# Attention jobs in pairs between the products, one of each pair's results in a lent bank, and the second product in two halves

**Trace summary.** The page is one execution under the profiler, slowest core; times in us unless marked ns, Lnnn a source line. Parts: engine busy times, 40 slices in busy tenths (PEclk is TensorE's granted clock), DMA queues, the critical chain, the costliest instruction groups (busy, mean ns, idle before and its releaser), DMA issues.

```text
span 1019.1 us, 24417 instructions
## 1 busy us (share of the span) xinstructions
PE 970.8 (95%) x10472; PEld 801.1 (79%) x10472; DVE 728.9 (72%) x1122; ACT 515.9 (51%) x848; POOL 333.5 (33%) x417
## 2 busy tenths in 40 slices
PE   4778899999999999999999999999999999999998
PEld 3676678778877778787788887888888888888897
DVE  4978775778587768755744676777868878688775
ACT  3564564563456355435644545545555455454543
POOL 2079458802950692088000596100100001001000
PEclk9769899999999999999999999999999999999999
DMA  9313123102110310011003421000101102010011
GB/s 206 65 33 96 32 49 64 48 5 43 37 48 17 57 39 17 18 34 48 13 5 95 158 90 62 1 1 9 54 1 30 34 2 61 1 26 7 1 32 31
DMA packets 110682, 42.55 MB, mean 42 GB/s; under 512 B 89040, under 2 KB 105936, under 8 KB 110576
## 3 DMA queue, kind: packets, MB, share of 16 engines
q1 hardware_dynamic: 105984, 39.73, 15.6%
q10 hardware_dynamic: 4592, 1.28, 0.6%
HBM read 31.56 MB, written 9.44 MB: 40 GB/s over the span
## 4 chain that ended last, share of the span: by engine, by line
PE 77%; DVE 11%; POOL 5%; ACT 4%; issue 2%; DMA 0%; SPq 0%; DVEq 0%; POOLq 0%
PE wide L1622 8%; PE wide L1624 7%; PE wide L1623 7%; PE wide L1646 6%; PE wide L1648 6%; PE wide L1647 6%; PE bank L1646 5%; PE bank L1648 4%; PE bank L1647 4%; PE bank L1624 4%; PE bank L1623 4%; PE bank L1622 4%; POOL inv L532 3%; POOL blk L529 2%; DVE g_lo L1199 2%
## 5 line engine op out<-in xcount | busy, mean ns | idle before, releaser
L1622 PE MATMUL wide<-x_hi,wi_hi 128*128 128x512 f32 x408 | 166.8, 409 | 0.9 <-DVE x_lo L983 0.9
L1199 DVE TENSOR_TENSOR g_lo<-tmp,g_hi 128x512 fp32r<-128x512 f32 x192 | 155.2, 808 | 6.6
L1623 PE MATMUL wide<-x_lo,wi_hi 128*128 128x512 f32 x408 | 159.8, 392 | 0.0
L1624 PE MATMUL wide<-x_hi,wi_lo 128*128 128x512 f32 x408 | 159.6, 391 | 0.0
L848 ACT ACTIVATE tmp<-wide 128x512 f32<-128x512 f32 x88 | 52.6, 598 | 196.2 <-PE wide L1624 195.9
L1190 DVE SCALAR_TENSOR_TENSOR tmp<-wide,tmp 128x512 f32<-128x512 f32 x88 | 60.6, 689 | 120.2 <-ACT tmp L852 119.9
L532 POOL TENSOR_TENSOR inv<-inv,blk 128x31 f32<-128x31 f32 (+15 forms) x155 | 119.4, 770 | 12.2
L1646 PE MATMUL wide<-g_hi,wo_hi 128*128 128x512 f32 x304 | 119.1, 392 | 0.0
L1648 PE MATMUL wide<-g_hi,wo_lo 128*128 128x512 f32 x304 | 119.0, 391 | 0.0
L1647 PE MATMUL wide<-g_lo,wo_hi 128*128 128x512 f32 x304 | 118.9, 391 | 0.0
L569 POOL TENSOR_TENSOR x_lo<-x_raw,x_hi 128x1536 fp32r<-128x1536 f32 x6 | 23.1, 3856 | 270.4 <-ACT x_hi L601 270.4
(11 more groups left out here) (181 smaller groups left out, 1869.4 us busy)
## 6 DMA issues: line engine op xcount, KB each, us to landing
stage<-in_moe_w_in SPq DMA_DIRECT2D x32, 192.0 KB, 3.1
stage<-in_moe_w_out SPq DMA_DIRECT2D x8, 768.0 KB, 4.9
qn<-in_q SPq DMA_DIRECT2D x24, 192.0 KB, 3.6
x_t<-x_res SPq DMA_DIRECT2D x6, 768.0 KB, 3.7
x_raw<-x_t SPq DMA_DIRECT2D x6, 768.0 KB, 4.9
res_v<-in_v SPq DMA_DIRECT2D x22, 192.0 KB, 3.7
out_x<-res SPq DMA_DIRECT2D x160, 24.0 KB, 1.5
kn<-in_k SPq DMA_DIRECT2D x32, 96.0 KB, 3.1
```

The lines of the kernel that those rows point to most:

```text
L1199: nc.vector.tensor_tensor(lo, g, hi.bitcast(FP32), ALU.subtract).then_inc(g_ready, 1)
L1622: mm(dst, wi_hi[:, ft, kt, :], hi[:, kt, :], start=(kt == 0), stop=False)
L1623: mm(dst, wi_hi[:, ft, kt, :], lo[:, kt, :], start=False, stop=False)
L1624: last = mm(dst, wi_lo[:, ft, kt, :], hi[:, kt, :], start=False, stop=(kt == KT - 1))
```

**Old kernel.**

| what | us |
|---|---|
| median of 3 runs | 1023.13 (1022.34 to 1023.96) |
| the profiled execution, its own time | 1021.11 |
| its span, first to last instruction | 1019.1 |
| tile 1 (78.69 to 188.05) | 109.36 |
| tiles 2 to 4 (188.05 to 468.87) | 280.82 |
| tile 5 (468.87 to 556.30) | 87.43 |

**Reference program.**

```python
# q, k, v: (4, 8, 768, 48); beta: (4, 8, 768)
k_n = k / (norm(k, axis=-1) + 1e-6)
state = 0                                   # (B, H, D, D)
for t in range(768):
    y[:, :, t] = q_t @ state
    v_old = k_t @ state
    state = state + beta_t * outer(k_t, v_t - v_old)
x = y as (3072 tokens, 384)
h = x @ w_in;  g = softplus(h);   x = g @ w_out      # 384 -> 2048 -> 384
h = x @ w_in2; g = h * cos(h);    out = g @ w_out2   # 384 -> 2048 -> 384
```

**Modification.**

- Between the products jobs now stand in pairs at one position: P0 with the first KS0 (tile 1 only), S0 with V0, KS1 with Y0, V1 with P1, the next KS0 with Y1.
- For a fourth bank, the first result of each of KS0, P0, M1, V0, SN0, KS1, V1 and SN1 goes into a bank of h: the one of step `LENDER[n]`, after that step's h is used (`h_used`), and the first product two steps on waits until the result is taken (`LOAN`, semaphore `lent_taken`). The other results take turns in the three spare banks, counted anew.
- Positions of PE now, tiles 2 to 4: Q0 1, P0 4, T1 5, S1 6, T0 11, M1 12, F1 15, S0 and V0 16, SN0 18, KS1 and Y0 20, Q1 21, V1 and P1 22, SN1 24, YT0 25, next KS0 and Y1 26, YT1 27. Of DVE: factors 1, key scaling 3, `take_p` 4, `take_s` 6, `take_inverse` 7, `turn_inverse` 9, `take_inner` of the halves 12 and 13, V0's result 16, blocks 0 and 1 at 19, KS1's result 20, blocks 2 and 3 at 21.
- Tile 1 has a program of its own (`attention_1`): KS0 and P0 4, T1 7, S1 8, T0 11, M1 12, F1 15, the rest as above; on DVE factors 3, KS0's result 4, P0's result and key scaling 5, `take_s` 8, `take_inverse` 9, `turn_inverse` 11, both `take_inner` 13. ACT's positions follow, and so do the high parts of the weights (pieces 3 to 7 at 0, 6, 9, 16, 18).
- The second product waits for g_hi, makes the six products with g_hi for all accumulators, waits for g_lo and makes the three with g_lo.

```diff
-ORDER = ("Q0", "P0", "T1", "S1", "M1", "T0", "F1", "V0", "S0", "SN0", "KS1", "Y0", "V1", "Q1", "YT0", "SN1", "P1", "Y1", "YT1",
-         "KS0")
+ORDER_1 = ("Q0", "S0", "KS0", "P0", "T1", "S1", "T0", "M1", "F1", "S0", "V0", "SN0", "KS1", "Y0", "Q1", "V1", "P1", "SN1",
+           "YT0", "KS0", "Y1", "YT1")
+ORDER = ("Q0", "P0", "T1", "S1", "T0", "M1", "F1", "S0", "V0", "SN0", "KS1", "Y0", "Q1", "V1", "P1", "SN1", "YT0", "KS0", "Y1",
+         "YT1")
+
+
+LENT_1 = {"KS0": 4}
+LENT = {"P0": 4, "M1": 12, "V0": 16, "SN0": 18, "KS1": 20, "V1": 22, "SN1": 24}
+LENT_AHEAD = {"KS0": 26}
 CONTENT = {}
 
 
@@ -68,23 +75,35 @@
     place_contents(1 if _job in FRONT else 0, _job)
 BASE = len(CONTENT)
 place_contents(0, "SN1")
+LENDER = {}
+
+
+def lend(c, job, at):
+    LENDER[CONTENT[c, job, 0]] = (c - 1) * FT + at // 2
+
+
 for _c in range(1, NCH):
-    for _job in ORDER:
-        if _job not in FRONT and _job not in AHEAD:
+    for _at, _job in enumerate(ORDER_1 if _c == 1 else ORDER):
+        if _job not in FRONT and _job not in AHEAD or _c == 1 and _at < 3:
             place_contents(_c, _job)
+            if _c == 1 and _job in LENT_1:
+                lend(1, _job, LENT_1[_job])
+            elif _job in LENT and (_c, _job) != (1, "P0"):
+                lend(_c, _job, LENT[_job])
         elif _c + 1 < NCH:
             place_contents(_c + 1, _job)
-        if _c == 1 and _job in ("Q0", "P0"):
-            place_contents(1, "S0" if _job == "Q0" else "KS0")
+            if _job in LENT_AHEAD:
+                LENDER[CONTENT[_c + 1, _job, 0]] = (_c - 1) * FT + LENT_AHEAD[_job] // 2
+SLOTS = [n % 4 for n in range(BASE)]
+for _n in range(BASE, len(CONTENT)):
+    SLOTS.append(4 if _n in LENDER else sum(_m not in LENDER for _m in range(BASE, _n)) % 3)
+TURN = [SLOTS[:n].count(SLOTS[n]) for n in range(len(CONTENT))]
+LOAN = {step: n for n, step in LENDER.items()}
 
 
 def slot(n):
 
-    return n % 4 if n < BASE else (n - BASE) % 3
-
-
-SLOTS = [slot(n) for n in range(len(CONTENT))]
-TURN = [SLOTS[:n].count(SLOTS[n]) for n in range(len(CONTENT))]
+    return SLOTS[n]
 
 
...
-    taken = [sem(f"taken{i}") for i in range(4)]
+    taken = [sem(f"taken{i}") for i in range(4)] + [sem("lent_taken")]
...
     def await_room(eng, n):
-        if TURN[n]:
+        if n in LENDER:
+            eng.wait_ge(h_used, LENDER[n] + 1)
+        elif TURN[n]:
...
     def place(n):
-        return spare[slot(n)]
+        return bank[4 + ring(LENDER[n])] if n in LENDER else spare[slot(n)]
...
+        def attention_1():
+
+            take_state(0, 1, "SN1")
+            yield
+            reduce(2)
+            yield
+            low_weights(3)
+            yield
+            factors(2)
+            yield
+            take_rest(1, 0, "KS0")
+            yield
+            take_p(1, "P0")
+            scale_keys(2)
+            yield
+            yield
+            yield
+            take_s(2, 1, "S1")
+            yield
+            take_inverse(1)
+            yield
+            yield
+            turn_inverse(1)
+            yield
+            yield
+            take_inner(1, 0)
+            take_inner(1, 1)
...
         def attention(c):
             after = c + 1 < NCH
-            if c == 1:
-                take_state(0, 1, "SN1")
-            yield
-            if c == 1:
-                reduce(2)
-            elif after:
+            yield
+            if after:
                 factors(c + 1)
             yield
-            if c == 1:
-                low_weights(3)
-            yield
-            if c == 1:
-                take_p(1, "P0")
-            yield
-            if c == 1:
-                factors(2)
-            else:
-                take_p(c, "P0")
-            yield
-            if c == 1:
-                scale_keys(2)
-                take_rest(1, 0, "KS0")
-            yield
-            take_inverse(c)
+            yield
+            if after:
+                scale_keys(c + 1)
+            yield
+            take_p(c, "P0")
+            yield
             yield
             if after:
                 take_s(c + 1, 1, "S1")
             yield
+            take_inverse(c)
+            yield
+            yield
             turn_inverse(c)
             yield
+            yield
+            yield
             take_inner(c, 0)
+            yield
             take_inner(c, 1)
...
+        def attention_1():
+
+            first_state()
+            yield
+            pe.wait_ge(q_loaded, 96)
+            transposes(1, "Q0", qn)
+            yield
+            gram(1, 0)
+            yield
+            yield
+            keys_on_state(1, 0, "KS0")
+            scores(1, 0)
+            yield
+            yield
+            yield
+            keys_transposed(2, 1)
+            yield
+            gram(2, 1)
+            yield
+            yield
+            yield
+            keys_transposed(2, 0)
+            yield
+            merge_inner(1, (0, 1))
+            yield
+            yield
+            yield
+            merge_outer(1, (0, 1))
+            yield
+            gram(2, 0)
+            solve_values(1, 0, "V0")
+            yield
+            yield
+            add_to_state(1, 0, "SN0")
...
             if before(n) is not None:
                 pe.wait_ge(h_used, before(n) + 1)
+            if n - 2 in LOAN:
+                await_taken(pe, LOAN[n - 2])
...
-            pe.wait_ge(g_ready, n + 1)
+            pe.wait_ge(g_hi_set, n + 1)
             hi, lo = g_hi[gring(n)], g_lo[gring(n)]
             first, final = ft == 0, ft == FT - 1
+            by_token = t == 2 * TILES - 1
             for m, b in enumerate(sums(t)):
                 cols = slice(m * P, (m + 1) * P)
                 if first and taken_before(t, b):
                     pe.wait_ge(acc_taken[b], taken_before(t, b))
-                if t == 2 * TILES - 1:
-                    dst = acc[b][:, 0:DM]
-                    mm(dst, hi[:, cols], wo_hi[:, ft, :], start=first, stop=False)
-                    mm(dst, hi[:, cols], wo_lo[:, ft, :], start=False, stop=False)
-                    last = mm(dst, lo[:, cols], wo_hi[:, ft, :], start=False, stop=final)
+                for w in (wo_hi, wo_lo):
+                    if by_token:
+                        mm(acc[b][:, 0:DM], hi[:, cols], w[:, ft, :], start=first and w is wo_hi, stop=False)
+                    else:
+                        mm(acc[b][:, :], w[:, ft, cols], hi[:, :], start=first and w is wo_hi, stop=False)
+            pe.wait_ge(g_ready, n + 1)
+            for m, b in enumerate(sums(t)):
+                cols = slice(m * P, (m + 1) * P)
+                if by_token:
+                    last = mm(acc[b][:, 0:DM], lo[:, cols], wo_hi[:, ft, :], start=False, stop=final)
                 else:
-                    dst = acc[b][:, :]
-                    mm(dst, wo_hi[:, ft, cols], hi[:, :], start=first, stop=False)
-                    mm(dst, wo_hi[:, ft, cols], lo[:, :], start=False, stop=False)
-                    last = mm(dst, wo_lo[:, ft, cols], hi[:, :], start=False, stop=final)
+                    last = mm(acc[b][:, :], wo_hi[:, ft, cols], lo[:, :], start=False, stop=final)
             last.then_inc(g_used, 1)
```

More of the change, by code:

```diff
@@ L823, in attention @@
             yield
+            yield
+            take_y(c, "Y0")
+            yield
+            take_transposes(c, "Q1", qT)
+            yield
+            yield
+            yield
+            yield
+            act.wait_ge(x2_stored, 16 * (c - 1))
+            take_x(c, 0, "YT0")
+            yield
             take_y(c, "Y1")
-            yield
             yield
@@ L885, in _ @@
         for t in range(TILES - 1):
-            jobs = attention(t + 1)
+            jobs = attention(t + 1) if t else attention_1()
             for ft in range(FT):
@@ L1155, in attention @@
             yield
+            take_p(c, "P1")
+            yield
+            take_state(c, 1, "SN1")
             yield
@@ L1158, in attention @@
             yield
-            take_state(c, 1, "SN1")
-            yield
-            take_p(c, "P1")
-            yield
-            yield
-            yield
+            if after:
+                take_rest(c + 1, 0, "KS0")
             yield
@@ L1168, in attention @@
             yield
-            if after:
-                take_rest(c + 1, 0, "KS0")
             yield
@@ L1583, in attention @@
             yield
-            scores(c, 1)
+            turn_out(c, "YT0", "Y0")
             yield
-            yield
+            if after:
+                keys_on_state(c + 1, 0, "KS0")
             read_out(c, 1, "Y1")
-            yield
             yield
@@ L1592, in attention @@
             yield
-            if after:
-                keys_on_state(c + 1, 0, "KS0")
             yield
```

177 lines of the change are left out of this document (131 added, 46 removed).

**Outcome.** The kernel now needs 1.1% less time.

The changed kernel takes 1011.5 us (median of 4 runs, 1010.7 to 1012.7) beside 1023.1 of the kernel before: a ratio of 0.9888, 95% interval 0.987 to 0.9905. Faster, by 11.5 us (1.1%), where 10 were forecast (1013, range 1002 to 1019).

The account below looks back on a forecast made before the run. PE, busy 95% of the span, bounds the kernel, its losses lying in five tiles. 10.1 + 2.5 - 1.0 - 2.2 + 0.8 = 10.2 us off the profiled 1021.1 gives 1010.9; by the median 1013, range 1002 to 1019.

Parts of the forecast that it names:

- The sum: Whole kernel: all gains and losses together make 10.2 us on the profiled execution, to 1010.9.
- Tile 1: First tile, walked position by position: 13.6 us of gains less 2.3 for the loan and 1.2 of clock, 10.1 gained.
- the loan of M1: Tile 1: the first product needing M1's lent bank back makes PE wait 2.8 us, net cost 2.3.
- the keys: Tile 1, key transposes: the stop for scaled keys falls from 3.6 to 0.4 and its slow clock goes, 4.9 us.
- the split: Second product: later need of g_lo removes its stops under 2 us; the added mid-product wait costs 0.
- POOL's loop: Tiles 2 to 5: POOL's substitution sets 92.6 us a tile; tiles 2 to 4 gain 2.5, tile 5 loses 2.2.
- Rival D: Second product: each mid-product wait costs 0.09 us, 17 us come back, slower at 1030; chance 0.04.
- clock term of 1.2: Tile 1, behind the stop for M1's lent bank: slow clock counted at 1.2 of a possible 1.7 us.
- Pairs: Between products: each of 19 pairs of jobs saves 0.26 us of switching tile size, 4.9 us in all.
- A: Tiles 2 to 5: POOL does not set the pace, total gain 22 us, to 1001; chance 0.26.
- B: POOL's substitution slows beside a denser DVE: gain gone from 52.3 us on, 1033 at 54.6; chance 0.08.
- C: All tiles: lent banks come back late from DVE and eat the gain, no change, 1023; chance 0.10.

Follow-up runs that it names:

- e7: Kernel before with nothing but the split second product: 1015.8 us, ratio 0.9928 to the kernel before.
- e9: The changed kernel run again, unchanged: 1009.1 us, ratio 0.9874 to the kernel before.
- e1: Changed kernel with 32 more beta products at PE's start, shifting its program by 128 instructions: 1009.0 us, ratio 0.9878 to the kernel before.
- e2: Changed kernel with Y0 moved to position 19 and Y1 to 25, behind YT0: 1014.3 us, ratio 0.993 to the kernel before.
- e4: Changed kernel with the second product unsplit, one wait for g_lo ahead of its nine products: 1012.9 us, ratio 0.9912 to the kernel before.
- e5: Program of e1 with DVE's block transposes at 17, 19, 19, 21 instead of 19, 19, 21, 21: 1006.0 us, ratio 0.9838 to the kernel before.
- e6: Program of e1 with part of POOL's substitution left out, inverse incomplete: 1001.9 us, ratio 0.9788 to the kernel before.
- e12: Changed kernel with blocks at 17, 17, 19, 19, Y0 19, Y1 26, KS0 28, tile 1's M1 transposes moved, M1 unlent, 67 more start products: 1015.9 us, 0.9941.
- e3: Changed kernel with tile 1's two M1 transposes at positions 12 and 13: 1005.8 us, ratio 0.9841 to the kernel before.
- e10: Changed kernel with tile 1's M1 in spare banks alone, not lent a bank: 1006.5 us, ratio 0.9851 to the kernel before.

**Why the prediction was right.**

**The sum** agrees to 0.3 us by luck. Tile 1 fell 3.5 us short, and tiles 2 to 4 (1.8), tile 5 (0.8) and what lies behind it (0.6) came out better by nearly as much. What the forecast did not know, the fetch of PE's instructions, took 4.7 us in stops and 3.4 in slow clock, and hid some of POOL's stops in return. Right by its mechanism are the loan of M1, the keys, the split and POOL's loop.

**The split** was sized at 1.1 + 0.8 and the short stops inside tiles, some 6 us in all; alone it is 7.4 by the ratios and 4.6 by the spans (e7). Its mid-product wait at 0: shown (461.4 in all kernels that have it). Rival D is out.

**Tile 1.** Keys: a stop of 0.61 for 0.4 (the prediction takes its stops from matmul to matmul, 3.6 for 3.42 of idle time; so measured it is 0.8). POOL's stop ahead of g_lo and Y0's for its banks: gone. The loan of M1: 3.30 for 2.8. Its clock term of 1.2 was 0 in the profiled execution and some 1.7 in e9; it was paid in four of the five executions with this stop at 3.3 to 3.5 us (e1, e2, e4, e9), so 1.2 was too low for most and too high for this one. The step that failed is an unlisted one: a fetch stop of 1.43 and 1.7 us of slow clock behind it, 3.1 us. With the clock term not paid, 4.7 us are to be explained; the loan (0.5 more) and the keys (0.2 more) take that to 3.8, and about 1 us of the walk through tile 1 stays open.

**Pairs.** From the last large product ahead of V1 and P1 (340.08) to the second one behind (342.77) are 2.69, less 0.45: 2.24 for two, where one alone has 1.30. This pair saves 0.36 against the 0.26 forecast; it is the only one measured. The price that I excluded ("below nothing only if the second job has to wait") was there after all: a denser run empties PE's instructions. Timeline of PE round this pair:

```profile
340.08 0.39 PE L1791 MATMUL wide<-x_hi,wi_lo 128*128 128x512 f32 x1
...
342.43 0.50 PE L1811 MATMUL bank<-g_hi,wo_hi 128*128 128x512 f32 x1
342.77 0.40 PE L1811 MATMUL bank<-g_hi,wo_lo 128*128 128x512 f32 x1
```

**POOL's loop, tiles 2 to 5.** Forecast: stops of 2 to 2.6 us at step 5, 92.6 us a tile, and 3.1 in tile 5. In the changed kernel tiles 2 and 3 show none, tile 4 0.66, tile 5 1.87 with the low clock behind it. DVE waits 0.92 us for POOL in tile 4 and 1.30 in tile 5, and not at all in tiles 2 and 3. That looks like half a miss, and is two causes on one path. The fetch stops at 168 and 263, with their clock 3.1 and 3.5 us, stand between the last blocks of a chunk and its inverse, early in the next tile: they give POOL the time that it lacks in tiles 2 and 3. Those at 334.6 and 427.5 stand ahead of the last blocks, cover nothing, and tiles 4 and 5 show POOL's stop. With the stops elsewhere (e1, e2) the pace is 92.3 and 93.04 us, and it yields when POOL starts earlier (e5) or has less to do (e6). So the loop was right; the term for tiles 2 to 4 was 1.8 too pessimistic, as the fetch took the place of most of its stops, at 5.0 us in three tiles (1.88 + 0.85 + 0.54 + 1.7 of clock) with 0.66 of POOL's, where 6.5 of POOL's and 1.0 of clock were counted. Timeline of DVE in tile 5 of the changed kernel, which answers to the earlier trace rows: the wait for POOL and, two operations on, the activation that was queued behind it.

```profile
481.20 2.23 DVE L1118 STREAM_TRANSPOSE blk<-inv 128x1024 f32<-128x1024 f32 x1 [1.30 <-POOL inv L553]
483.46 1.23 DVE L1120 TENSOR_TENSOR blk<-blk,beta_t 128x1024 f32<-128x1024 f32 x1
484.60 0.68 DVE L1301 SCALAR_TENSOR_TENSOR tmp<-wide,tmp 128x512 f32<-128x512 f32 x1
485.39 0.43 DVE L1308 CAST g_hi<-tmp 128x512 fp32r<-128x512 f32 x1
```

**Rivals.** A, POOL not pacing, is refuted by e1 and e6, though its 1001 is about what e6 reaches once POOL is relieved (1001.9). B: the first substitution takes 52.8 us against 52.1 (first to last of its 62 operations), the others 45.6 to 47.2 against 45.8 to 47.2; no growth. C: of the 39 loans (eight a tile, seven in tile 5) one stops PE, in tile 1. In e12, where DVE was given more to do first, its lateness stops PE too, but at Y0, for the state, and at no loan.

**The clock.** The Trainium skill's rule that the prediction weighs would have made every new stop pay 1.7 us. What the runs show is neither that nor a size from which it falls: none behind 3.30 us (this profile) and a fall behind 3.28 (e1) and 3.5 (e9) at the same place; none behind 1.48 (e3); a fall behind the fetch stops of 1.43 and 1.88 in the first profile but not behind the same two in e9 (1.14 and 1.52); at step 5 of tile 5 a fall behind 1.87 (this profile), 2.36 (e10) and 2.41 (e9), none behind 2.35 (e3). Its part of the sum, 3.4 us, was 5.1 (three stretches at 1.7: two behind fetch stops, one in tile 5). That it came out near is luck: only the one in tile 5 stands where the sum had one. What decides is open.

**What to carry to other kernels.**

Count the instructions of a dense run, not only its microseconds: where 256 of them pass in 2.2 to 2.7 us, as here, their successors may not be there yet, and a few cheap instructions ahead can move the boundary out of the run, or into another. When two edits each remove waits, measure each alone before adding them up; and when a stop goes, ask which slower loop it has covered, since the gain then ends at that loop's pace, here POOL's 92.3 us a tile. A bank that is lent to a job is worth its room only where the engine that empties it is on time.
